# Two mixture-of-experts experts cut into half pairs, the first pair placed inside the routing of the last chunk, weights in a ring of three

## The chip, the core and the metric

The kernel runs on one core of a Trainium2 chip. The metric is the device time of one execution in microseconds (us). A core has TensorE (PE: matmuls and transposes through an identity), VectorE (DVE), ScalarE (ACT), GpSimd (POOL) and SyncE (SP), each with an instruction stream of its own that runs in order; they meet at semaphores only. DMA moves data between DRAM and the on-chip memory.

## The reference, cut to what matters

A gated linear attention over 2 batches of 768 tokens, then a token and channel mixer, then a mixture of experts. The last two stages are those that the change touches:

```python
# mixer, channel half: u is (2, 768, 384), w_ch1 384x1536, w_ch2 1536x384
x = u + np.maximum(u @ w_ch1, 0.0) @ w_ch2
# experts: E = 8, w1[e] 384x1024, w2[e] 1024x384
logits = x @ w_gate
local_gate = 1.0 / (1.0 + np.exp(-(x @ w_local)))
for s in range(S):            # in each batch
    fresh_e = argmax(logits[s])
    e = fresh_e if s == 0 or local_gate[s] < 0.5 else prev_e
    prev_e = e
    p = softmax(logits[s])
    out[s] = p[e] * (np.maximum(x[s] @ w1[e], 0.0) @ w2[e])
```

A token keeps the expert of the token before it where its local gate is 0.5 or more, so the choice is a chain over the sequence.

## The kernel before

Every float32 product is made of three matmuls (`split_mm`, lines 1094 to 1096): an operand is split into a rounded part, hi, and the rest, lo, and hi·hi, hi·lo and lo·hi are summed. ScalarE casts hi, VectorE subtracts to get lo (line 856 for the experts' weights, 933 for the mixer's hidden layer, 913 and POOL's 610 for the mixer's weights).

`schedule()` (line 72) writes out one list of steps, and each engine walks it and issues its share of each step, so the list is the order of the work on all engines. Attention steps are A, B, C, X; G and U are the token mixer; S1 and S2 are the channel mixer's two layers, for a block j of 384 hidden columns (4 of them) and a chunk ch of 384 tokens (4 of them, 2 in a batch); W and W2 split a block's weights; E splits one of 12 pieces of an expert's weights. A chunk whose S2 of the last block is done is routed: V turns its rows back (three transposes each, into `vrow`), L computes logits, TS, TC and T bring the choices across partitions and scan them (DVE lines 980 to 989 and 996 to 999), M gives each token its slot, and POOL scatters the chunk's three tiles of 128 rows into `sorted_rows` in DRAM by indirect DMA (line 644). An expert owns a region of `sorted_rows`, and a token's slot is its rank in that expert. F works out whether any expert has more than 256 rows.

The last chunk is routed when the mixer has ended. All tiles then have to land before expert 0 is read (ACT waits for `rows_out`, then `load_rows`, line 762). Meanwhile PE runs `keep_busy` (line 1089): 6 and then 20 matmuls of 512 columns whose result nobody reads. Then the experts run one after the other, 256 rows each: `x_transpose` (line 1298), `up` with the weights stationary and 256 rows moving (72 matmuls), `down` with 384 columns moving (48 matmuls); ACT and DVE split the next expert's weights beside it. SP's queue brings the weights into two raw slots, each expert's as two halves of 1536 KB (lines 486 and 489). POOL scatters each 128 finished rows to the output (line 659). At the end, PE, DVE, ACT and SP each look at N_OVER = 5 numbers, one after the other, and branch past an extra tile's code for each (PE: lines 1341 and 1342).

## Time and profile before

| what | value |
|---|---|
| runs (3) | 481.91, 483.55, 489.57 us; median 483.55 |
| the profiled execution | 480.72 us, its span 478.9 us |
| PE busy | 444.4 us, 93% of the span |
| VectorE, ScalarE, GpSimd busy | 272.0, 159.9, 79.2 us |
| mean granted TensorE clock | 0.972 of full speed |

The span is the time from the first to the last instruction; the execution has 1.8 us around it. A matmul's record is longer than its share of the engine, since matmuls are pipelined: its cost is the distance from one start to the next. Busy shares are averages over stages, so a change to one stage is read in that stage.

### The profile page before, as it was taken

The numbers are of one execution on the slowest core, as the hardware profiler recorded it, in microseconds if no ns is written. First come the engines' busy times: TensorE is split into PE (matmuls) and PEld (weight loads), VectorE is DVE, ScalarE is ACT, GpSimd is POOL, SyncE is SP. The second block draws the span as 40 slices with busy tenths as digits, with TensorE's granted clock in tenths as the row PEclk, the third lists the DMA queues.
The fourth block names the chain that finished last, engine by engine and source line by source line (L and its number), as shares of the span: only waits on it lengthen the run. The fifth ranks groups of instructions, "written<-read, shape, count | busy, mean of one in ns | idle before, by whom it ended". The sixth has DMA issues, their size and how long they took to land.

```text
span 478.9 us, 7748 instructions
## 1 busy us (share of the span) xinstructions
PE 444.4 (93%) x3046; PEld 430.9 (90%) x3046; DVE 272.0 (57%) x529; ACT 159.9 (33%) x315; POOL 79.2 (17%) x94
## 2 busy tenths in 40 slices
PE   4999899999999999998999999769999999999990
PEld 4998889999999899998999999548999999999990
DVE  7888553664846542463755556534385595595520
ACT  2223253132331112441253331511174474465310
POOL 2014220020220002003040100340011111121100
PEclk9999999999999999998999999887999999999996
DMA  9999215908063008701313016130627568551000
GB/s 148 198 255 174 53 49 168 214 18 165 3 148 100 0 1 330 295 3 51 99 51 99 1 18 247 50 110 7 213 96 232 202 219 263 188 189 59 30 17 20
DMA packets 76138, 57.27 MB, mean 120 GB/s; under 512 B 52402, under 2 KB 71630, under 8 KB 76096
## 3 DMA queue, kind: packets, MB, share of 16 engines
q1 hardware_dynamic: 72000, 48.80, 38.7%
q0 software_dynamic: 1792, 4.73, 2.6%
q10 hardware_dynamic: 2304, 3.16, 2.3%
q8 instruction: 28, 0.46, 0.4%
q14 instruction: 14, 0.11, 0.1%
HBM read 48.79 MB, written 8.68 MB: 120 GB/s over the span
## 4 chain that ended last, share of the span: by engine, by line
PE 81%; DVE 6%; DMA 4%; issue 3%; POOL 2%; ACT 1%; SPq 1%; POOLq 0%; ACTq 0%; DVEq 0%
PE bank L1094 21%; PE bank L1096 21%; PE bank L1095 21%; PE bank L1162 3%; PE bank L1111 3%; PE bank L1131 2%; PE bank L1158 2%; PE bank L1147 2%; PE bank L1249 1%; PE bank L1206 1%; PE bank L1298 1%; DMA sorted_rows<-vrow,idx_rows 1%; DMA qb<-in_q 1%; PE bank L1123 1%; POOL sorted_rows L644 1%
## 5 line engine op out<-in xcount | busy, mean ns | idle before, releaser
L933 DVE SCALAR_TENSOR_TENSOR hc_lo<-bank,hc_hi 128x384 fp32r<-128x384 f32 x48 | 26.6, 556 | 49.5 <-ACT hc_hi L733 49.5
L733 ACT ACTIVATE hc_hi<-bank 128x384 fp32r<-128x384 f32 x48 | 23.5, 491 | 90.3 <-PE bank L1096 89.6
L1094 PE MATMUL bank<-hc_hi,wc_hi 128*128 128x384 f32 x144 | 49.9, 346 | 2.2 <-ACT vrow L738 2.2
L1094 PE MATMUL bank<-ut_hi,wc_hi 128*128 128x384 f32 x144 | 49.5, 344 | 1.0 <-DVE vt L942 1.0
L1095 PE MATMUL bank<-hc_lo,wc_hi 128*128 128x384 f32 x144 | 49.0, 341 | 0.0
L1096 PE MATMUL bank<-hc_hi,wc_lo 128*128 128x384 f32 x144 | 48.9, 340 | 0.0
L1096 PE MATMUL bank<-ut_hi,wc_lo 128*128 128x384 f32 x144 | 48.3, 336 | 0.0
L1095 PE MATMUL bank<-ut_lo,wc_hi 128*128 128x384 f32 x144 | 48.3, 335 | 0.0
L942 DVE TENSOR_TENSOR vt<-bank,vt 128x384 f32<-128x384 f32 x48 | 25.9, 555 | 31.5 <-PE bank L1096 31.3
L774 ACT ACTIVATE hT_hi<-bank 128x512 fp32r<-128x512 f32 x32 | 19.1, 598 | 71.1 <-PE bank L1096 70.8
L1028 DVE SCALAR_TENSOR_TENSOR hT_lo<-bank,hT_hi 128x512 fp32r<-128x512 f32 x32 | 22.1, 691 | 28.5 <-ACT hT_hi L774 28.5
L659 POOL DMA_INDIRECT out_y<-y_out,dest x16 | 17.4, 1088 | 95.6 <-DVE y_out L1040 53.9
L856 DVE TENSOR_TENSOR expert_even_lo<-raw_expert,expert_even_hi 128x512 fp32r<-128x512 f32 x48 | 31.2, 687 | 0.9 <-ACT expert_even_hi L766 0.9
L856 DVE TENSOR_TENSOR expert_odd_lo<-raw_expert,expert_odd_hi 128x512 fp32r<-128x512 f32 x48 | 30.4, 683 | 0.9 <-ACT expert_odd_hi L766 0.9
L644 POOL DMA_INDIRECT sorted_rows<-vrow,idx_rows x12 | 15.2, 1268 | 89.1 <-DVE vrow L1010 60.0
L1094 PEld LDWEIGHTS bank<-hc_hi,wc_hi 128*128 128x128 f32 x144 | 27.6, 191 | 2.4 <-issue 2.3
L1094 PE MATMUL bank<-xT_hi,expert_even_hi 128*128 128x256 f32 x96 | 28.4, 295 | 1.2 <-DVE xT_lo L1033 1.2
L1094 PEld LDWEIGHTS bank<-ut_hi,wc_hi 128*128 128x128 f32 x144 | 27.1, 188 | 1.9 <-DVE vt L942 1.4
L1096 PE MATMUL bank<-xT_hi,expert_even_lo 128*128 128x256 f32 x96 | 28.1, 293 | 0.0
L1095 PE MATMUL bank<-xT_lo,expert_even_hi 128*128 128x256 f32 x96 | 28.1, 293 | 0.0
L1096 PEld LDWEIGHTS bank<-hc_hi,wc_lo 128*128 128x128 f32 x144 | 27.6, 192 | 0.0
L1095 PEld LDWEIGHTS bank<-hc_lo,wc_hi 128*128 128x128 f32 x144 | 27.6, 191 | 0.0
(181 smaller groups left out, 1149.9 us busy)
## 6 DMA issues: line engine op xcount, KB each, us to landing
raw_expert<-in_moe_w SPq DMA_DIRECT2D x16, 1536.0 KB, 7.6
route_sb<-in_moe_w_ch SPq DMA_DIRECT2D x10, 576.0 KB, 5.2
raw_late<-in_moe_w_ch SPq DMA_DIRECT2D x6, 576.0 KB, 4.7
sorted_rows<-yrow SPq DMA_DIRECT2D x16, 193.0 KB, 4.3
xg<-sorted_rows ACTq DMA_DIRECT2D x16, 193.0 KB, 3.7
ab<-in_alpha SPq DMA_DIRECT2D x12, 192.0 KB, 5.5
kb<-in_k SPq DMA_DIRECT2D x12, 192.0 KB, 5.1
qb<-in_q SPq DMA_DIRECT2D x12, 192.0 KB, 5.1
```

Source lines behind the costliest of these rows:

```text
L644: g.indirect_dma_start(sorted_rows, bass.IndirectOffsetOnAxis(ap=idx_rows[:, j:j + 1].bitcast(U32), axis=0), vrow[:, r, :], None).then_inc ...
L659: g.indirect_dma_start(out_rows, bass.IndirectOffsetOnAxis(ap=dest[:, j:j + 1].bitcast(U32), axis=0), y_out[h], None, bounds_check=NTOK - ...
L733: a.activation(hc[0][:, s[3], :], src[:, 0:TW], ACT.Relu).then_inc(mix_hi, 1)
L774: a.activation(hT_pair(hT[0], g), up_bank(q, g)[:, :].rearrange("p (m t) -> p m t", m=2), ACT.Relu).then_inc(hhi_ok, 1)
L856: ins = d.tensor_tensor(lo, whole, hi.bitcast(F32), ALU.subtract)
L933: ins = d.scalar_tensor_tensor(lo, src, 0.0, hi.bitcast(F32), ALU.max, ALU.subtract)
L942: d.tensor_tensor(tt, group_bank(g)[:, 0:TW], tt, ALU.add).then_inc(mix_dve, 1)
L1028: d.scalar_tensor_tensor(hT_pair(hT[1], g), up_bank(q, g)[:, :].rearrange("p (m t) -> p m t", m=2), 0.0, hT_pair(hT[0], g).bitcast(F32), A ...
L1094: mm(dst, left[0], right[0], start=start, stop=False)
L1095: mm(dst, left[0], right[1], start=False, stop=False)
L1096: return mm(dst, left[1], right[0], start=False, stop=stop)
L1111: last = tr(bank[bk][:, p * P:(p + 1) * P], src[n % 2][:, p * P:(p + 1) * P], ident[:])
```

## The change

Experts 0 and 1 are cut into halves of 128 rows. Pair 0 is the first half of both, pair 1 the second half of both (`row_of`). So that the first halves are complete after chunk 2, the rank carried from chunk 2 into chunk 3 is raised to at least 128 for these two experts (`held`); tokens of chunk 3 go to slot 128 and above, and rows that stay empty hold the padding written in advance. In a pair the rows are stationary and the weights move, 512 columns at a time (`tile_up_half`); the result is therefore turned back by four transposes a tile (`tile_turn`) before `tile_down`. Pair 0 is interleaved with the routing of chunk 3, and `keep_busy` is gone. The mixer's last two blocks now finish chunk 2 first, then chunk 3; V, L and T steps of the earlier chunks are spread between the mixer's groups; all 24 weight pieces of experts 0 and 1 are split inside the mixer, where 12 were. Weights lie in a ring of three slots, the lo part written over the raw one, and each half is loaded when the matmuls that read its slot are done. N_OVER is 6, and the branches at the end are nested, so that the first that isn't taken skips all; POOL reads its numbers later.

```diff
-N_OVER = (NTOK - 1) // PW
+EARLY = 2
+N_OVER = (NTOK - 1) // PW + 1
 REGION = NTOK + PW
...
+    def logits(ch):
+        return [("LR", ch, r) for r in range(RT)] + [("L", ch)]
...
-    c0, c1, c2, c3 = channel(1)
-    steps += [("W", NB)] + g + weight2(NB) + rows(0) + [("L", 0)] + u[:3] + turned(0) + u[3:] + [("M", 0)]
-    a, z = FB + 1, 2 * FB + KD + 4
-    steps += c0[:a] + rows(1) + [("L", 1)] + c0[a:z] + turned(1) + c0[z:] + [("M", 1)]
-    pieces = [("E", 0, c) for c in range(N_SPLIT)]
-    for x, after in ((c1, (0, 1, 6, 7)), (c2, (0, 1, 6, 7)), (c3, (1, 2, 3, 4))):
-        groups = [y for y in x if y[0] in ("S1", "S2")]
-        for n in after:
-            x.insert(x.index(groups[n]) + 1, pieces.pop(0))
-    assert not pieces
-    steps += c1 + c2
-    at = next(i for i, x in enumerate(c3) if x[0] == "S1" and x[2] == NCH - 1)
-    first, second = c3[:at], c3[at:]
-    steps += first + second[:1] + rows(2) + [("L", 2)] + second[1:3] + turned(2) + second[3:5] + [("M", 2)] + second[5:]
-    v = rows(3)
-    steps += [("L", 3), ("TS", 3), ("TC", 3)] + v[:2] + [("T", 3)] + v[2:] + [("M", 3), ("F", 0)]
-    steps += [("E", 1, c) for c in range(N_SPLIT)]
+    c0, c1 = channel(1)[:2]
+    l0, l1, l2 = logits(0), logits(1), logits(2)
+    v0, v1, v2, v3 = (rows(ch) for ch in range(NCH))
+    steps += [("W", NB), g[0], l0[0], g[1]] + weight2(NB) + l0[1:]
+    steps += [u[0], v0[0], u[1], v0[1]] + turned(0) + [u[2], v0[2]] + u[3:5] + [("M", 0)] + u[5:]
+    def behind(block, n, *extra):
+        groups = [y for y in block if y[0] in ("S1", "S2")]
+        at = block.index(groups[n]) + 1
+        block[at:at] = extra
+    behind(c0, 0, l1[0])
+    behind(c0, 1, l1[1])
+    behind(c0, 2, *l1[2:])
+    behind(c0, 5, *turned(1))
+    behind(c0, 6, v1[0])
+    behind(c0, 7, v1[1])
+    behind(c0, 8, v1[2], ("M", 1))
+    pieces = [("E", e, c) for e in range(EARLY) for c in range(N_SPLIT)]
+    for n in range(N_SPLIT):
+        behind(c1, n, pieces.pop(0))
+    steps += c0 + c1
+    def part(j, ch):
+        return [("S1", j, ch, f) for f in range(FB)] + [("S2", j, ch, i) for i in range(KD)]
+    last = NCH - 1
+    a, b, c, z = part(NB - 2, last - 1), part(NB - 1, last - 1), part(NB - 2, last), part(NB - 1, last)
+    w = 2 * NB - 1
+    for x in (a, b):
+        for n in (0, 1, 3, 4, 5):
+            behind(x, n, pieces.pop(0))
+    behind(a, FB - 1, ("W", w))
+    for f in range(FB):
+        behind(a, FB + f, ("W2", w, f))
+    behind(c, 0, *l2)
+    behind(c, 1, v2[0], *turned(2))
+    behind(c, 2, v2[1])
+    behind(c, 3, ("M", 2))
+    behind(c, 4, v2[2])
+    behind(z, 2, *pieces)
+    steps += a + b + c + z
+    def pair(kind, q):
+        return [(kind, q, i, g) for i in range(2) for g in range(2)]
+    up, turn, down = (pair(x, 0) for x in ("UP", "TURN", "DOWN"))
+    steps += [("XT", 0, 0), ("XT", 0, 1)] + logits(last) + [up[0], ("TS", last), ("TC", last), v3[0], ("T", last)] + v3[1:]
+    steps += [up[1], ("M", last), up[2], ("F1",), up[3], ("F2",)] + turn + [("E", EARLY, c) for c in range(N_SPLIT // 2)]
+    steps += down[:3] + [("XT", 1, 0), ("XT", 1, 1), down[3]]
+    up, turn, down = (pair(x, 1) for x in ("UP", "TURN", "DOWN"))
+    rest = [("E", EARLY, c) for c in range(N_SPLIT // 2, N_SPLIT)]
+    steps += up[:3] + [turn[0]] + rest[0:2] + [up[3], turn[1]] + rest[2:4] + turn[2:] + rest[4:]
+    steps += down[:3] + [("XT", 2, 0), ("XT", 2, 1), down[3]]
...
+        slots = [expert(0, 0, 2 * EXPERT), expert(1, EXPERT, 3 * EXPERT), expert(2, third, third + EXPERT)]
...
+            whole, at[0] = take(f"expert{i}_raw", EXPERT), raw_at
+            lo, at[0] = take(f"expert{i}_lo", EXPERT, F32R), hi_at
+            hi, at[0] = take(f"expert{i}_hi", EXPERT, F32R), off
...
+            return bank[(4, 3, 3, 4)[2 * q + h] if q < EARLY else 5 + (2 * q + h + 1) % 3]
...
+            return h * REGION + q * P if q < EARLY else q * REGION + h * P
...
+            sp.wait_ge(mix_ready, number[("S1", NB - 2, NCH - 1, FB - 1)] + 1)
+            for ch in range(NCH - 1):
+                sp.wait_ge(rows_out[ch], 16 * RT)
+            load_rows(0)
+            sp.wait_ge(mix_ready, number[("S2", NB - 1, NCH - 1, KD - 1)] + 1)
+            load_up(2)
+            sp.wait_ge(rows_out[NCH - 1], 16 * RT)
+            load_rows(1)
+            for h in range(2):
+                sp.wait_ge(xg_in[1][h], 16)
+            load_down(2)
+            sp.wait_ge(yrow_ok, 2)
+            sp.wait_ge(meta_ok, 2)
+            load_rows(2)
+            sp.wait_ge(w2_in[2], 16)
+            sp.wait_ge(tile_up, tile_no(1, 0, 1) + 1)
+            load_up(3)
+            sp.wait_ge(w_in[3], 16)
+            sp.wait_ge(tile_up, tile_no(1, 1, 1) + 1)
+            load_up(4)
+            sp.wait_ge(w_in[4], 16)
+            sp.wait_ge(y2_ok, 3)
+            load_down(3)
+            sp.wait_ge(w2_in[3], 16)
+            sp.wait_ge(y2_ok, 4)
+            load_down(4)
+            for e in range(5, E):
+                sp.wait_ge(w2_in[e - 1], 16)
+                sp.wait_ge(up_ok, up_no(e - RING, KF // 2 - 1) + 1)
+                load_up(e)
+                sp.wait_ge(w_in[e], 16)
+                sp.wait_ge(y2_ok, 2 * (e - RING) + 2)
+                load_down(e)
 
...
+            put(g.memset(held[0:EARLY, :], float(P)))
...
-                    link(d.tensor_copy(carry[:, 2 * ch + 1:2 * ch + 2], ranks[:, TW - 1:TW]))
+                    if ch == NCH - 2:
+                        link(d.tensor_tensor(carry[:, 2 * ch + 1:2 * ch + 2], ranks[:, TW - 1:TW], held, ALU.max))
+                    else:
...
+                if q == E - 3:
+                    pool.wait_ge(plan_ok, 4)
+                    owners = [pool.value_load(over_i[0:1, o:o + 1], min_val=0, max_val=E) for o in range(N_OVER)]
...
+                elif kind == "UP":
+                    _, q, i, g = s
+                    act.wait_ge(tile_up, tile_no(q, i, g) + 1)
+                    a.activation(hh[i][:, g * 512:(g + 1) * 512], bank[tile_bank(q, i, g)][:, :],
+                                 ACT.Relu).then_inc(tile_relu, 1)
+                elif kind == "TURN":
+                    _, q, i, g = s
+                    act.wait_ge(tile_T, tile_no(q, i, g) + 1)
+                    a.copy(tile_hT(hT[0], i, g),
+                           bank[tile_bank(q, i, g)][:, :].rearrange("p (m t) -> p m t", m=4)).then_inc(tile_hi, 1)
...
+            def tile_up_half(q, i, g):
+                b = tile_bank(q, i, g)
+                if q == 0 and b in MIX:
+                    wait_drained(pe, number[("V", NCH - 1, 2 * i + g - 1)])
+                if q == 1 and (i, g) == (0, 0):
+                    pe.wait_ge(plan_ok, 4)
+                    pe.wait_ge(w_ok, NCH)
+                    pe.wait_ge(tile_lo, 4)
+                pe.wait_ge(xT_ok, 2 * q + i + 1)
+                pe.wait_ge(split_ok, i + 1)
+                _, hi, lo = slots[i]
+                for k in range(KD):
+                    cols = slice(k * F + g * 512, k * F + (g + 1) * 512)
+                    last = split_mm(bank[b][:, :], [x[:, k, i * P:(i + 1) * P] for x in xT], (hi[:, cols], lo[:, cols]),
+                                    k == 0, k == KD - 1)
+                last.then_inc(tile_up, 1)
+            def tile_turn(q, i, g):
+                pe.wait_ge(tile_relu, tile_no(q, i, g) + 1)
+                for m in range(4):
+                    o = g * 512 + m * P
+                    last = tr(bank[tile_bank(q, i, g)][:, m * P:(m + 1) * P], hh[i][:, o:o + P], ident[:])
+                last.then_inc(tile_T, 1)
+            def tile_down(q, i, g):
+                if g == 0:
+                    pe.wait_ge(yrow_ok, 2) if q else pe.wait_ge(rows_ok, NCH)
+                pe.wait_ge(tile_lo, tile_no(q, i, g) + 1)
+                _, hi, lo = slots[i]
+                for m in range(4 * g, 4 * g + 4):
+                    cols = slice(KD * F + m * D, KD * F + (m + 1) * D)
+                    last = split_mm(y_bank(q, i)[:, 0:D], [x[:, m, i * P:(i + 1) * P] for x in hT],
+                                    (hi[:, cols], lo[:, cols]), m == 0, m == KF - 1)
+                if g:
+                    last.then_inc(y2_ok, 1)
...
-            keep_busy(20)
-            pe.wait_ge(plan_ok, 4)
-            pe.wait_ge(rows_ok, NCH)
-            for n in range(len(groups) - len(MIX), len(groups)):
-                wait_drained(pe, n)
-            x_transpose(0)
-            for q in range(E):
+            for q in range(EARLY, E):
                 up(q)
                 if q + 1 < E:
-                    x_transpose(q + 1)
+                    x_transpose(q + 1, 0)
+                    x_transpose(q + 1, 1)
                 down(q, 0)
                 down(q, 1)
-            for o in range(N_OVER):
-                e = pe.value_load(over_i[0:1, o:o + 1], min_val=0, max_val=E)
-                with pe.If(e < E):
-                    x_transpose(E + o)
+            pe.wait_ge(plan_ok, 4)
+            with ExitStack() as used:
+                for o in range(N_OVER):
+                    e = pe.value_load(over_i[0:1, o:o + 1], min_val=0, max_val=E)
+                    used.enter_context(pe.If(e < E))
+                    x_transpose(E + o, 0)
+                    x_transpose(E + o, 1)
                     up(E + o)
                     down(E + o, 0)
                     down(E + o, 1)
...
```

PE at the end of the mixer, before: `hc` and `wc` are the mixer's hidden layer and weights, `wgl` the gate's, `xg` an expert's rows.

```order
L1096 MATMUL bank<-hc_hi,wc_1_lo 128x384
L1249 MATMUL bank<-wgl,vt 128x9 x9
L1258 MATMUL bank<-ident,route_sb 8x128 x3
L1233 MATMUL bank<-ident,vt 128x128 x6
L1266 MATMUL bank<-ident,route_sb 8x128 x3
L1233 MATMUL bank<-ident,vt 128x128 x3
L1089 MATMUL bank<-expert_even_hi 128x512 x6
L1281 MATMUL bank<-sum_and_each,route_sb 128x9 x3
...
L1089 MATMUL bank<-expert_even_hi 128x512 x20
L1298 MATMUL bank<-ident,xg_112 128x128 x3
L1298 MATMUL bank<-ident,xg_113 128x128 x3
```

The same place now (`expert_hi` is moving, `xT` stationary, `hh` the hidden rows to be turned):

```order
L1225 MATMUL bank<-hc_hi,wc_1_lo 128x384
L1237 MATMUL bank<-ident,xg_109 128x128 x3
L1237 MATMUL bank<-ident,xg_110 128x128 x3
L1456 MATMUL bank<-wgl,vt 128x9 x9
L1223 MATMUL bank<-expert_hi,xT_hi 128x512
L1224 MATMUL bank<-expert_lo,xT_hi 128x512
...
L1225 MATMUL bank<-expert_hi,xT_lo 128x512
L1466 MATMUL bank<-ident,route_sb 8x128 x3
L1440 MATMUL bank<-ident,vt 128x128 x3
L1474 MATMUL bank<-ident,route_sb 8x128 x3
L1440 MATMUL bank<-ident,vt 128x128 x6
L1223 MATMUL bank<-expert_hi,xT_hi 128x512
```

The rows of `keep_busy` (L1089) are gone. An expert's first matmuls come behind the logits of chunk 3, and each step of the routing (L1466, L1440, L1474, and further on L1483) stands between two groups of nine.

VectorE in the mixer's second block of the second batch, before (`vt` is the mixer's output, `expert_..._lo` a weight piece):

```order
L933 SCALAR_TENSOR_TENSOR hc_lo<-bank,hc_hi 128x384
L856 TENSOR_TENSOR expert_even_lo<-raw_expert,expert_even_hi 128x512
L933 SCALAR_TENSOR_TENSOR hc_lo<-bank,hc_hi 128x384
L942 TENSOR_TENSOR vt<-bank,vt 128x384 x3
L933 SCALAR_TENSOR_TENSOR hc_lo<-bank,hc_hi 128x384
L856 TENSOR_TENSOR expert_even_lo<-raw_expert,expert_even_hi 128x512
L913 TENSOR_TENSOR wc_0_lo<-raw_late,wc_0_hi 128x384
L933 SCALAR_TENSOR_TENSOR hc_lo<-bank,hc_hi 128x384
L856 TENSOR_TENSOR expert_even_lo<-raw_expert,expert_even_hi 128x512
L913 TENSOR_TENSOR wc_0_lo<-raw_late,wc_0_hi 128x384
```

And now:

```order
L1077 SCALAR_TENSOR_TENSOR hc_lo<-bank,hc_hi 128x384
L978 TENSOR_TENSOR expert_lo<-expert_raw,expert_hi 128x512
L1077 SCALAR_TENSOR_TENSOR hc_lo<-bank,hc_hi 128x384
L978 TENSOR_TENSOR expert_lo<-expert_raw,expert_hi 128x512
L1086 TENSOR_TENSOR vt<-bank,vt 128x384
L978 TENSOR_TENSOR expert_lo<-expert_raw,expert_hi 128x512
L1086 TENSOR_TENSOR vt<-bank,vt 128x384
L978 TENSOR_TENSOR expert_lo<-expert_raw,expert_hi 128x512
```

A weight piece stands behind each of the block's groups, where it stood behind two in six.

SP's queue for the weights and rows of the experts, now:

```order
L571 DMA xg_109<-sorted_rows 128x386 [waits rows_out1,rows_out2,rows_out0,mix_ready]
L571 DMA xg_110<-sorted_rows 128x386
L561 DMA expert_raw<-in_moe_w 128x3x1024 [waits mix_ready]
L571 DMA xg_111<-sorted_rows 128x386 [waits rows_out3]
L571 DMA xg_112<-sorted_rows 128x386
L565 DMA expert_raw<-in_moe_w 128x8x384 [waits xg_in11,xg_in10]
L571 DMA xg_109<-sorted_rows 128x386 [waits meta_ok,yrow_ok]
L571 DMA xg_110<-sorted_rows 128x386
L561 DMA expert_raw<-in_moe_w 128x3x1024 [waits tile_up,w2_in2]
L561 DMA expert_raw<-in_moe_w 128x3x1024 [waits tile_up,w_in3]
L565 DMA expert_raw<-in_moe_w 128x8x384 [waits y2_ok,w_in4]
L565 DMA expert_raw<-in_moe_w 128x8x384 [waits y2_ok,w2_in3]
```

The first rows (`xg_109`, `xg_110`) wait for the scatters of chunks 0 to 2 alone; the next ones for chunk 3's. Every half of a weight waits for the half before it to have landed, and for the matmuls of the expert whose slot it takes.

## Rows read from the trace of the kernel before

**Rows 1.** Stretches: us; busy of PE, PEld, DVE, ACT, POOL; granted clock; DMA share; GB/s.

```profile
220.00:230.00 10.00, 9.76 (x47) 9.79 (x48) 3.70 (x9) 1.97 (x7) 0.43 (x1) 0.83 0.01 2
...
299.56:324.84 25.28, 16.00 (x80) 12.36 (x80) 12.05 (x42) 9.22 (x19) 9.92 (x10) 0.82 0.24 79
```

**Rows 2.** The chain of waits from 285 us on: start, us, what.

```profile
299.59 0.57 DVE vt L942
300.20 2.19 PE bank L1249 x18
...
302.65 0.80 PE bank L1258 x3
...
304.73 0.65 PE bank L1266 x3
...
316.46 2.70 DMA sorted_rows<-vrow,idx_rows
...
319.66 3.07 DMA xg<-sorted_rows
...
353.43 0.66 PE bank L1298 x6
...
371.06 0.65 PE bank L1298 x6
```

**Rows 3.** Timeline of PE at the very end: start, us, the last matmul.

```profile
467.14 0.34 PE L1096 MATMUL bank<-expert_odd_hi,hT_lo 128*128 128x384 f32 x1
```

**Rows 4.** Timeline of PE: 21 matmuls in a row, 256 columns.

```profile
331.10 0.28 PE L1095 MATMUL bank<-xT_lo,expert_even_hi 128*128 128x256 f32 x1
...
333.50 0.28 PE L1094 MATMUL bank<-xT_hi,expert_even_hi 128*128 128x256 f32 x1
```

**Rows 5.** Timeline of PE: 17 matmuls in a row, 384 columns.

```profile
289.88 0.34 PE L1095 MATMUL bank<-ut_lo,wc_hi 128*128 128x384 f32 x1
...
292.65 0.34 PE L1096 MATMUL bank<-ut_hi,wc_lo 128*128 128x384 f32 x1
```

**Rows 6.** PE, who waited for whom, 170 to 325 us: total, times, longest.

```profile
PE bank L1094 <- ACT vrow L738: 2.2, 1, 2.2
```

**Rows 7.** Timeline of DVE: the scans of a chunk, and a piece in the mixer.

```profile
232.93 0.99 DVE L980 TENSOR_TENSOR_SCAN route_sb<-route_sb,bank 8x384 f32<-8x384 f32 x1
...
236.38 0.18 DVE L999 TENSOR_TENSOR route_sb<-route_sb 128x24 f32<-128x24 f32 x1
...
239.88 0.56 DVE L933 SCALAR_TENSOR_TENSOR hc_lo<-bank,hc_hi 128x384 fp32r<-128x384 f32 x1 [1.22 <-ACT hc_hi L733]
240.38 0.69 DVE L856 TENSOR_TENSOR expert_even_lo<-raw_expert,expert_even_hi 128x512 fp32r<-128x512 f32 x1
```

**Rows 8.** Timeline of POOL: scatters of chunks 1 and 3, the block split.

```profile
238.94 0.98 POOL L644 DMA_INDIRECT sorted_rows<-vrow,idx_rows  x1 [18.51 <-DVE vrow L1010]
...
241.49 0.96 POOL L644 DMA_INDIRECT sorted_rows<-vrow,idx_rows  x1 [0.30 <-issue]
...
311.74 4.42 POOL L644 DMA_INDIRECT sorted_rows<-vrow,idx_rows  x1 [0.30 <-issue]
```

**Rows 9.** Tile wc_lo: min/median/max ns, first and last start.

```profile
L913 DVE TENSOR_TENSOR wc_lo<-route_sb,wc_hi x15: 546/549/2723, 64.7 to 196.0; 128x384 fp32r<-128x384 f32 x15
...
L610 POOL TENSOR_TENSOR wc_lo<-raw_late,wc_hi x3: 2618/2670/2677, 217.8 to 262.8; 128x1152 fp32r<-128x1152 f32 x3
```

**Rows 10.** Line L486, the w1 half of an expert; landing min/median/max.

```profile
L486 SPq DMA_DIRECT2D raw_expert<-in_moe_w x8: 368/368/3964, 180.5 to 413.1; - x8
...
DMA to landing us min/median/max: 6.4/7.3/16.9
```

**Rows 11.** Line L1342, PE's branches at the end, ns as before.

```profile
L1342 PEldq COMPARE_BRANCH  x5: 358/2450/2760, 465.1 to 475.8; - x5
```

**Rows 12.** Line L194, the end of each engine's stream.

```profile
L194 POOLq DRAIN  x1: 2423/2423/2423, 472.5 to 472.5; - x1
L194 PEldq DRAIN  x1: 73/73/73, 478.6 to 478.6; - x1
```

343 lines of the change are left out of this document (185 added, 158 removed).

## The prediction

> **What bounds the kernel now.** I read the stretches first, then the chain of waits, then single engines around the places that the diff touches. TensorE is the bound: where the mixer and the experts run, its matmuls follow each other without a gap, at 0.120 us for 256 columns (20 steps in 2.40 us, [rows 4]) and 0.173 us for 384 (16 steps in 2.77 us, [rows 5]). An expert takes 17.63 us from one transposition of rows to the next [rows 2], which is 72 x 0.120 + 48 x 0.173 + 0.66 = 17.6, so nothing but matmuls is in it. The one large hole lies between the two: the mixer's last output is added at 299.59 and the first matmul of expert 0 comes at the end of the stretch at 324.84 [rows 1, 2]. In these 25.3 us VectorE and ScalarE are busy for 12.1 and 9.2 us; the chain runs through logits (2.19 us), the transposes and scans, three scatters, a landing of 2.70 us and the load of rows of 3.07 us [rows 2]. PE's 16.0 busy us there are mostly `keep_busy`. A second loss stands at the end: the last matmul starts at 467.14 [rows 3], and the span ends at 478.9.
>
> **Term 1, the join.** The sum runs from the end of the mixer (299.59) to the last matmul: 467.14 - 299.59 = 167.6 us before. What PE has to do there afterwards:
> - Two pairs. The weights move now, in 36 matmuls of 512 columns a pair. The trace has no clean row of 512; from 256 to 384 columns the step is 0.053 us, so 512 is estimated at 0.226, and 36 of them at 8.15 us. (The same columns cost 72 x 0.120 = 8.64 as 256.) `tile_down` is unchanged, 48 x 0.173 = 8.3. Turning back is new: 16 transposes a pair, at 0.66/6 = 0.11 us each [rows 2] 1.8 us. Together 18.2 a pair, 36.4 for both.
> - Rows brought in and turned for pair 0, pair 1 and expert 2: 3 x 0.66 = 2.0.
> - Routing of chunk 3: logits 2.2; from the first transposes at 302.65 to the end of the last at 304.73 + 0.65 are 2.7 us [rows 2], partly at the lower clock (0.82 over the stretch [rows 1]), with one V, the slots and the plan's matmuls still to add. 2.8 to 4.2, I take 3.0, since the engine will be busy around them.
> - Six experts: 6 x 16.95 + 5 x 0.66 = 105.0.
>
> The sum is 148.6. Then the waits. Take the mixer's end as 0. Pair 0's rows need only chunk 2's scatters: chunk 2's slots are asked for after two of the six groups of the block before the last, so 1.6 us for the last output group of that block, 9.4 us for the last block (54 x 0.173) and about 1 us of small work follow, 12 us. Against it stand 0.8 us for the slots, about 1 on VectorE, three scatters of 1.27 [rows 8], 2.7 to land and 3.1 to load plus half a microsecond for the second half: 11.9. That is a tie; I put 0.5 us on it. Chunk 3's own chain runs beside pair 0: logits done at 2.9, scans (3.63 us, [rows 7]) from about 6, slots at 9.9, scattered and landed at about 16.5, loaded at 20.3. PE asks for these rows only at 22.4, after eight groups of pair 0 and half its `tile_down`, so 2 us of slack. ScalarE and VectorE then have 0.6 and 0.7 us per turned tile, while PE spends 0.44 on turning it: the first is ready when the fourth is turned, and another 0.5 us is allowed. 149.6 us, so **18.0 us less**.
>
> `keep_busy` costs nothing to drop while real matmuls stand in its place; if they don't, the clock falls, which is a rival below. The ring's transfers are hidden on these numbers: halves take 7.3 us (median) [rows 10], one after the other from 29 (pair 1 has read expert 0's w1): ten halves end at about 105, and expert 7's pieces are wanted from 114 on. Expert 3 has its second half at 52 and is wanted at 61.
>
> **Term 2, the end.** PE's stream ends at 478.6, GpSimd's with a drain from 472.5 that takes 2.42 us, at 474.9 [rows 12]. PE is late because of five branches, up to 2.76 us each [rows 11]. With nested branches it takes one. Even that one at its longest comes before 474.9, since the first was met at 465.1, ahead of the last matmuls. GpSimd's end is next: **3.7 us less**. The bound below is nothing, if the one branch that jumps over six bodies costs as much as five. The Trainium skill, Runtime: NRT & Kernel Launch, section Instruction fetch mechanics, holds that a taken branch out of the window that is being read ahead forces a fetch of its target; by it the price goes by taken branches, of which one is left.
>
> **Term 3, the mixer.** Chunk 1's V steps used to wait 2.2 us on copies into `vrow` [rows 6], behind chunk 0's scatters; they now come some 15 us later, and the wait goes. Behind it the granted clock was 0.83 over 10 us [rows 1], another 1.7 us. That is 3.9 gained. New waits: the scans of chunk 2 (3.63 us on VectorE) now stand ahead of the third `hc_lo` of the block, on which the second output group waits for its bank; they start some 7 us into the block, that `hc_lo` is done at 11.2, and PE is there at 9.0: 2.2 us. Chunk 1's scans do the same in a looser place, 1.0. In block 1 of the second batch all twelve pieces of expert 0 are on VectorE: 12 x 0.69 + 12 x 0.56 + 3 x 0.55 [rows 7, 9] = 16.6 us of the block's 18.7 us, in order. It just fits, but bank by bank it comes late by about 1.0. Block 3's weights are first used 4.7 us after their step begins, where they had 14: 0.5 of hi, 1.15 of cast, 2.67 on GpSimd [rows 9] make 4.4, so 0.5 us allowed. In sum 4.7 lost, **0.8 us more**. From both sides: no new wait at all is -3.9, every new one doubled +5.5.
>
> **Sum.** 478.9 - 18.0 - 3.7 + 0.8 = 458.0 us of span, with the 1.8 us around it 459.8 profiled. Before, the profiled 480.72 lies 1.2 us under the lowest run and 2.8 under the median of 483.55; I add 1.2, as one run (489.57) pulls the three apart: **461 us**, 4.7% less.
>
> **A rule against the change.** The longest VectorE subtraction for the mixer's weights took 2.72 us where the median is 0.55 [rows 9], and one row of GpSimd's own subtraction lasts 2.67: they seem to exclude each other. The Trainium skill, SBUF — State Buffer, section "Who interferes with whom", says that a VectorE instruction with two SBUF inputs contends with a GpSimd instruction that reads SBUF, and that the second to issue blocks until the first is done. The pieces of experts 0 and 1 are such instructions, and 24 of them lie in the mixer now beside two of GpSimd's block splits. As a mechanism of this kernel it is rival B.
>
> **The rivals.**
> - **B, VectorE comes late in the mixer.** For it: 16.6 of 18.7 us, and the 2.72 us row. Each of the two splits (2.67 us) can hold VectorE once, nearly all of which reaches PE in a block without slack: 5.3 us, and 467. Against it: pieces stood near such splits before, and the piece rows beside them take 0.69.
> - **C, the second rows are late.** A scatter of chunk 3 took 4.42 us for a usual 0.96 [rows 8], 3.5 us over; with 2 us of slack PE would wait 1.5, and a lower clock in a stretch full of small matmuls, as before (0.82 over 25 us, [rows 1]), costs up to 4.5. Together 5: 466. Against it: that scatter had six pieces of VectorE and GpSimd's own register loads beside it, and both stand later now.
> - **D, the overlap isn't had.** If the first rows come only with chunk 3's (a queue or semaphore that the order doesn't show), the hole of 25 us stays, with nothing real in it; the end still gains 3.7, turning costs 3.6 and the wider matmuls give back 1.0: 478.9 - 3.7 + 2.6 + 0.8 + 3.0 = 481.6. The order speaks against it: SP's first row loads wait for chunks 0 to 2 only.
> - **E, the ring is the bound: slower than before.** SP waits for each half to land before it issues the next. Ten halves from 29 on must be in by about 132, so it decides from 10.3 us a half. The longest landing was 16.9 us [rows 10]; at that, the last half is in at 198, and expert 7's second layer can't begin before: about 60 us late, 520. At 12.6 us a half the kernel is level with before. Against it: 16.9 us is with four halves in flight at once, and one at a time they took 7.3.
> - **F, the mixer gains and loses nothing new**: -3.9 instead of +0.8, 4.7 less: 456.
>
> **Chances.** Forecast 0.57, B 0.15, C 0.10, F 0.09, D 0.04, E 0.02, and 0.03 for what I don't see. The forecast's own range is 457 to 465. To leave out no more than 2 in 10 it has to reach F, B and C: 454 to 469. A measurement of this kernel tells about 2% from no change, which is 473.9. Faster by over 2%: all but D, E and a part of the unseen, 0.92; within 2% 0.05; slower by over 2% 0.03.
>
> **What would show it.** Term 1: from the last mixer matmul to the last matmul 149 to 151 us, no wait on `xg` over 1 us, matmuls of 512 columns at 0.22 to 0.23. Term 2: PE's drain ahead of GpSimd's. Term 3: no wait on `vrow`, new waits on `hc_lo` in the blocks with scans. B would show as pieces of over 1 us and PE waiting for `hc_lo`; C as a wait on `xg` for pair 1 and a clock under 0.9 after the mixer; E as ScalarE waiting for a weight. The prediction is wrong as a whole if an expert runs over 256 rows, since an extra tile then follows the last expert with nothing beside it. With the reference's inputs expert 0 has 72 rows after three chunks and 18 in the last, so 128 + 18, and the largest expert has 250.

## The result, and the profile after

The changed kernel takes 460.89 us (median of four runs, 459.72 to 462.01) against 482.73 us for the kernel before on the same chip: a ratio of 0.9565, with a 95% interval of 0.9513 to 0.9616. It is 4.4% faster. The ratios here and below leave out the executions, such as the 489.57 us among those of before, that are more than 1.5% above the lowest of their kernel with a lower granted clock. The profiled execution took 459.86 us, with a span of 458.0 us and a mean granted TensorE clock of 0.993; before, it was 480.72, 478.9 and 0.972.

| stretch of the profiled execution | before | after | difference | predicted |
|---|---|---|---|---|
| up to the end of the mixer | 299.59 | 299.60 | 0.0 | +0.8 |
| end of the mixer to the last matmul | 167.55 | 150.35 | -17.2 | -18.0 |
| last matmul to the end of the span | 11.8 | 8.05 | -3.7 | -3.7 |
| span | 478.9 | 458.0 | -20.9 | -20.9 |

**The join.** This is the chain of waits of the changed kernel from the mixer's end on; it answers to [rows 2]. The columns are start, length (both us) and what ran.

```profile
299.76 0.66 PE bank L1237 x6
300.41 2.17 PE bank L1456 x18
304.79 0.33 PE bank L1466 x3
305.12 0.33 PE bank L1440 x3
305.44 0.34 PE bank L1474 x3
305.88 1.01 DVE route_sb L1124
307.05 0.94 DVE route_sb L1128
308.19 0.62 DVE route_sb L1136
308.86 0.83 PE bank L1483 x6
...
314.64 0.60 PE bank L1263 x4
...
323.20 0.66 PE bank L1237 x6
```

Line 1237 turns rows of tokens for an expert. Before, its first such step came 22.3 us after the mixer, behind the whole routing; now it is the first thing after the mixer (299.60 on the engine's own timeline), then come the logits of chunk 3 (line 1456), and the scans that used to leave PE without real work (lines 1124 to 1136) have pair 0's matmuls beside them. The stretches show it; the row of columns holds for every table of stretches below.

```profile
core 0: us, PE busy (x) PEld busy (x) DVE busy (x) ACT busy (x) POOL busy (x), PEclk, DMA share, GB/s
237.00:256.00 19.00, 19.00 (x112) 18.97 (x111) 16.55 (x28) 11.62 (x23) 2.69 (x1) 1.00 0.19 70
280.00:290.00 10.00, 7.89 (x40) 7.09 (x38) 4.50 (x15) 1.34 (x3) 0.00 (x0) 0.83 0.00 0
299.60:320.00 20.40, 19.92 (x125) 16.62 (x124) 12.57 (x43) 9.78 (x21) 4.12 (x7) 1.00 0.37 126
```

In the last of the three PE is busy for 19.92 of 20.40 us at the full clock, where the 25.3 us of [rows 1] had 16.0 busy us, mostly in matmuls that nobody reads, at 0.82. The second, 280 to 290, holds the largest new wait of the mixer. These are rows of the table of PE's waits (line that waited, what it waited for, us in total, times, longest):

```profile
PE bank L1223 <- DVE hc_lo L1077: 2.1, 1, 2.1
PE bank L1413 <- DVE ut_lo L1074: 1.7, 2, 0.9
PE bank L1440 <- DVE hc_lo L1077: 1.0, 1, 1.0
PE bank L1483 <- DVE route_sb L1136: 0.3, 1, 0.3
PE bank L1223 <- DVE hT_lo L1049: 0.2, 1, 0.2
```

The 2.2 us on `vrow` of [rows 6] is gone. The first three rows are waits on VectorE in the mixer, beside the scans of chunks 2, 0 and 1 (one of the two waits on `ut_lo`, 0.8 us, stands before 200 us and was there before the change); the last two are all that PE waits for in the join.

**The price of 512 columns**, from PE's timeline in pair 0 (start, length, matmul with its stationary and moving operand):

```profile
302.44 0.48 PE L1223 MATMUL bank<-expert_hi,xT_hi 128*128 128x512 f32 x1
302.76 0.39 PE L1224 MATMUL bank<-expert_lo,xT_hi 128*128 128x512 f32 x1
...
303.92 0.40 PE L1223 MATMUL bank<-expert_hi,xT_hi 128*128 128x512 f32 x1
```

From the second to the last row are five steps in 1.16 us, 0.232 each; over 27 in a row, from 325.78 to 332.08, it is 0.233. The first row, behind the small matmuls of the logits, takes 0.32 to the next start. The records are longer than the steps since matmuls overlap.

**The end.** PE's last matmul and the drains that close three engines' streams (line 234), to be set beside [rows 3, 12]; in the drain rows the times after the colon are the durations in ns, then the starts:

```profile
449.95 0.34 PE L1225 MATMUL bank<-expert_hi,hT_lo 128*128 128x384 f32 x1
```

```profile
L234 PEldq DRAIN  x1: 73/73/73, 451.7 to 451.7; - x1
L234 DVEq DRAIN  x1: 63/63/63, 451.9 to 451.9; - x1
L234 POOLq DRAIN  x1: 2423/2423/2423, 455.3 to 455.3; - x1
```

PE is done 3.6 us before GpSimd's drain begins, where before it came 6.1 us behind it.

### The profile page after: what moved, and what is told of

Read it like the earlier page. It is cut to its first block, busy times and chain, and to the rows that moved or that the text cites. A ratio compares the mean times of both kernels' runs of the same rounds, so it can differ in the third digit from the quotient of the medians.

```text
span 458.0 us, 7580 instructions
## 1 busy us (share of the span) xinstructions
PE 435.7 (95%) x2980; PEld 419.8 (92%) x2980; DVE 271.5 (59%) x529; ACT 164.0 (36%) x323; POOL 75.1 (16%) x96
## 4 chain that ended last, share of the span: by engine, by line
PE 83%; DVE 7%; DMA 3%; issue 2%; ACT 1%; POOL 1%; SPq 1%; ACTq 0%; DVEq 0%; POOLq 0%
PE bank L1223 22%; PE bank L1225 21%; PE bank L1224 21%; PE bank L1369 4%; PE bank L1338 3%; PE bank L1318 3%; PE bank L1365 2%; PE bank L1354 2%; PE bank L1456 2%; DMA xg<-sorted_rows 1%; DMA qb<-in_q 1%; PE bank L1413 1%; PE bank L1237 1%; PE bank L1330 1%; DVE route_sb L1124 1%
## 5 line engine op out<-in xcount | busy, mean ns | idle before, releaser
L978 DVE TENSOR_TENSOR expert_lo<-expert_raw,expert_hi 128x512 fp32r<-128x512 f32 x96 | 63.6, 699 | 1.6 <-ACT expert_hi L901 1.6
L1223 PE MATMUL bank<-expert_hi,hT_hi 128*128 128x384 f32 x128 | 43.8, 342 | 0.2 <-DVE hT_lo L1049 0.2
L1225 PE MATMUL bank<-expert_hi,hT_lo 128*128 128x384 f32 x128 | 43.1, 337 | 0.0
L1224 PE MATMUL bank<-expert_lo,hT_hi 128*128 128x384 f32 x128 | 43.1, 336 | 0.0
L1225 PE MATMUL bank<-xT_hi,expert_lo 128*128 128x256 f32 x144 | 40.5, 281 | 0.0
L1224 PE MATMUL bank<-xT_lo,expert_hi 128*128 128x256 f32 x144 | 40.5, 281 | 0.0
L1223 PE MATMUL bank<-xT_hi,expert_hi 128*128 128x256 f32 x144 | 40.5, 281 | 0.0
L901 ACT CAST expert_hi<-expert_raw 128x512 fp32r<-128x512 f32 x60 | 33.2, 627 | 1.9 <-issue 1.9
L905 ACT ACTIVATE hT_hi<-bank 128x512 fp32r<-128x512 f32 x24 | 14.4, 599 | 47.3 <-PE bank L1225 47.1
L1176 DVE SCALAR_TENSOR_TENSOR hT_lo<-bank,hT_hi 128x512 fp32r<-128x512 f32 x24 | 16.6, 690 | 19.3 <-ACT hT_hi L905 19.2
```

The source lines that it names most:

```text
L901: a.copy(hi, whole).then_inc(e_hi, 1)
L905: a.activation(hT_pair(hT[0], g), up_bank(q, g)[:, :].rearrange("p (m t) -> p m t", m=2), ACT.Relu).then_inc(hhi_ok, 1)
L978: ins = d.tensor_tensor(lo, whole, hi.bitcast(F32), ALU.subtract)
L1176: d.scalar_tensor_tensor(hT_pair(hT[1], g), up_bank(q, g)[:, :].rearrange("p (m t) -> p m t", m=2), 0.0, hT_pair(hT[0], g).bitcast(F32), A ...
L1223: mm(dst, left[0], right[0], start=start, stop=False)
L1224: mm(dst, left[0], right[1], start=False, stop=False)
```

## The experiments

All edits are to the changed kernel unless the text says "before". `e1`, `e4`, `e6` and `e7` are one execution each, the profiled one, so they are read by their stages.

### The end: branches flat or nested

`e1_flat_pe` puts TensorE's six branches back one after the other:

```diff
-            with ExitStack() as used:
-                for o in range(N_OVER):
-                    e = pe.value_load(over_i[0:1, o:o + 1], min_val=0, max_val=E)
-                    used.enter_context(pe.If(e < E))
+            for o in range(N_OVER):
+                e = pe.value_load(over_i[0:1, o:o + 1], min_val=0, max_val=E)
+                with pe.If(e < E):
```

> The changed kernel with one thing undone: TensorE's branches at the end stand one after the other again (six), while the other engines keep theirs nested. Theory (term 2: the span ended with TensorE's branches, then with GpSimd's drain): in the kernel before, five took 14.4 us from 464.2 to 478.6. The first now comes at 447.0; six at 3.2 us less the first's shorter one give an end near 464.5, so a span of about 464.7 against 458.0, +6.7 us. Rival (the end was bound by the last scatter all along, and the gain of 3.7 us came from elsewhere): span 458, within 1 us.

It took 466.88 us, and from the last matmul to the end were 15.2 us instead of 8.05. The branches and the drains of that kernel:

```profile
L1514 PEldq COMPARE_BRANCH  x6: 358/2522/2830, 447.8 to 462.2; - x6
L234 PEldq DRAIN  x1: 73/73/73, 464.7 to 464.7; - x1
L234 POOLq DRAIN  x1: 2422/2422/2422, 455.5 to 455.5; - x1
```

GpSimd ends where it did, and PE alone ends 13 us later than with nested branches (464.7 for 451.7); the span pays the 7.1 of it that stick out. `e2_before_nested_pe` makes the opposite edit in the kernel before, with TensorE's five branches nested and nothing else:

> The kernel before with one part of the change: TensorE's five branches at the end are nested, nothing else. Theory (term 2): TensorE's stream ends ahead of GpSimd's drain, the span falls from 478.9 to about 475.2, -3.7 us or 0.8%. Rival (one branch over all bodies costs as much as five): no change. A second rival: VectorE's or ScalarE's own flat branches are next, then less than 3.7; VectorE's ended at 472.5, so they shouldn't be.

It took 478.32 us (477.11 to 481.66), a ratio of 0.9922 with 0.9891 to 0.9954: 3.8 us. The profiled execution is the longest of the six, so only its end is read: the last matmul starts at 471.63 and the span ends at 479.9, 8.3 us later for 11.8 before, because now GpSimd ends last:

```profile
L194 PEldq DRAIN  x1: 73/73/73, 473.2 to 473.2; - x1
L194 DVEq DRAIN  x1: 17/17/17, 476.8 to 476.8; - x1
L194 POOLq DRAIN  x1: 2423/2423/2423, 477.2 to 477.2; - x1
```

This edit alone gives 3.5 us in the profile and 3.8 between the medians, so the 3.7 of the change belong to the branches and not to the new order. The Trainium skill, Runtime: NRT & Kernel Launch, section Instruction fetch mechanics, says that a taken branch out of the window that is read ahead forces a fetch of its target. The rows agree in part. The queue for instructions, on the page of the profile (packets, MB, share), has three more packets with six flat branches than with nested ones, first `e1`, then the changed kernel:

```profile
q8 instruction: 29, 0.48, 0.4%
q8 instruction: 26, 0.43, 0.4%
```

Before, it has 28 with five flat branches and 26 in `e2`. Five taken branches fewer end PE 13.0 us earlier, 2.6 each with the load of its number. But one of the six took 0.36 us, so not every taken branch pays, and the one that is left when they are nested takes 3.71, more than any flat one.

### The join: is it the interleaving, and what was `keep_busy` worth

`e4_routing_first` keeps the pairs but lets chunk 3's routing run first and pair 0 after it:

```diff
-    steps += ... logits(last) + [up[0], ("TS", last), ("TC", last), v3[0], ("T", last)] + v3[1:]
-    steps += [up[1], ("M", last), up[2], ("F1",), up[3], ("F2",)] + turn + [...]
+    steps += ... logits(last) + [("TS", last), ("TC", last), v3[0], ("T", last)] + v3[1:]
+    steps += [("M", last), ("F1",), ("F2",)] + up + turn + [...]
```

> The changed kernel without the overlap of pair 0's first layer with the routing of chunk 3: logits, transposes, slots and plan come first, then the four groups of nine matmuls. Theory (term 1: the matmuls of pair 0 cover the scans and the plan's steps): TensorE waits for the scans (about 3.5 us) and for the plan's steps (about 1.7), so +5 to +6 us, and if the granted clock falls in that gap another 1.7 to 3.4: span 463.5 to 467. Rival (the landing of chunk 3's rows is what bounds the join, and the order ahead of it is free): within 1 us of 458.0, with a wait on xg for pair 1 in the changed kernel, which its trace would have to show.

It took 468.47 us. From the mixer's end to the last matmul were 159.1 us for 150.35, 8.8 more. PE's waits and one stretch of that kernel:

```profile
PE bank L1237 <- DMA xg<-sorted_rows: 2.2, 1, 2.2
PE bank L1483 <- DVE route_sb L1136: 2.0, 1, 2.0
PE bank L1501 <- DVE route_sb L1164: 1.3, 1, 1.3
```

```profile
300.00:310.00 10.00, 6.48 (x48) 5.29 (x46) 7.08 (x30) 2.83 (x7) 0.00 (x1) 0.73 0.45 157
```

PE is busy for 6.48 us of ten. The granted clock is at half of full speed for 10.2 us, from 304.5; PE is busy for 6.87 of them, and a step of 512 columns takes 0.43 us there for 0.233, so the lower clock costs about 3.4 us, an estimate. With it the three waits, 5.5 us for the changed kernel's 0.5, make the 8.8. So pair 0's matmuls between the routing steps do two things, they fill the scans' time and they leave no gap behind which the clock falls. The 2.2 us on `xg` don't belong to them: that wait stands near 380 us, for an expert's rows, and the changed kernel itself has it in some executions, as a later part shows. The interleaving is worth the other 6.6.

`e5_before_no_busy` takes the 26 idle matmuls out of the kernel before:

```diff
-                        keep_busy(6)
...
-            keep_busy(20)
```

> The kernel before without keep_busy, nothing else. The prediction put the removal at nothing as long as real matmuls stand in its place. Theory: with nothing in its place TensorE does almost nothing from 306 to 322 us, the granted clock stays at 0.50 for longer behind it, and the experts' first matmuls run at half speed for up to 3.4 us more: 0 to +2 us, up to 0.4%. Rival: keep_busy itself delays the slots' matmuls of the last chunk, and without it the kernel is up to 1 us faster.

It took 482.22 us (480.31 to 488.62, ten runs), a ratio of 1.0017 with 0.9989 to 1.0044. No difference can be measured, and one of more than 2.1 us is excluded. The mean granted clock of the executions in the ratio is lower without it, 0.96 for 0.97 at the median, so the idle matmuls did keep the clock up for longer, and it bought no time that shows. Nothing of the gain that can be measured comes or goes with `keep_busy`.

### The mixer: what the scans' place costs

In `e3_late_scans` the scans (`turned`) of all three early chunks stand one or more groups later, so that the sums which PE waits for are ahead of them on VectorE:

```diff
-    steps += [u[0], v0[0], u[1], v0[1]] + turned(0) + [u[2], v0[2]] + u[3:5] + [("M", 0)] + u[5:]
+    steps += [u[0], v0[0], u[1], v0[1], u[2], v0[2]] + turned(0) + u[3:] + [("M", 0)]
-    behind(c0, 5, *turned(1))
-    behind(c0, 8, v1[2], ("M", 1))
+    behind(c0, 8, v1[2], *turned(1))
+    behind(c0, 10, ("M", 1))
-    behind(c, 1, v2[0], *turned(2))
-    behind(c, 2, v2[1])
+    behind(c, 1, v2[0])
+    behind(c, 2, v2[1], *turned(2))
```

> The changed kernel with the scans of chunks 0, 1 and 2 (TS, TC, T) moved behind one more group of the mixer, and the slots of chunks 0 and 1 one to two groups later, so that the third lo part of a block is subtracted ahead of the scans. Theory (term 3: the scans on VectorE stand ahead of a lo part on which TensorE waits for its bank): the waits of 2.1, 1.7 and 1.0 us go, span 453.5 to 455, -3 to -4.5 us (0.7 to 1%). Rival: the slots come too late for pair 0's rows or the wait only moves to the next bank; span 457 to 459, and TensorE shows a wait on xg or on hc_lo of about the same size.

It took 455.27 us (453.94 to 456.35), a ratio to before of 0.9443 (0.9399 to 0.9487). The first rows are turned at 293.90 for 299.60, 5.7 us earlier, which is the sum of the wait of chunk 2's scans (2.1), the lower clock behind it (1.7), chunk 1's wait (1.0) and one of the two on `ut_lo` (0.9). The stretch from 280 to 290 in that kernel:

```profile
280.00:290.00 10.00, 9.91 (x59) 9.34 (x58) 5.30 (x17) 2.05 (x5) 2.91 (x3) 1.00 0.17 61
```

9.91 busy us for 7.89, and a clock of 1.00 for 0.83. In the join 1.7 us were given back, in a wait that the changed kernel's first profile doesn't have (SP's and ScalarE's issues, then PE's row):

```profile
359.24 0.37 SPq L565 DMA_DIRECT2D expert_raw<-in_moe_w  x1
359.40 0.85 ACTq L897 DMA_DIRECT2D xg<-sorted_rows  x2
```

```profile
367.89 0.55 PE L1237 MATMUL bank<-ident,xg 128*128 128x128 f32 x3 [1.85 <-DMA xg<-sorted_rows]
```

SP issues a half of an expert's weights, 1536 KB, and 0.16 us later ScalarE asks for two tiles of rows, 193 KB each. The rows take over 8 us, and PE waits 1.85. These are the landing times of all loads of rows, first in this kernel and then in the changed one:

```profile
DMA to landing us min/median/max: 2.4/3.6/8.1
```

```profile
DMA to landing us min/median/max: 2.4/3.7/6.4
```

The distance between the two issues doesn't decide: with 0.10 us in the changed kernel (the 6.4) and 0.23 in `e11` nothing waited, while `e4` waited with 0.63 and `e10`, below, with 0.84.

`e9_late_chunk2` moves only chunk 2's scans, the last pair of lines of the diff above, and was run on one chip with a second run of the changed kernel (`e10_changed_again`).

> The changed kernel with the scans of chunk 2 alone moved behind the third hc_lo of their block. Theory: of the 5.7 us by which the late scans brought pair 0's rows forward, 2.1 were this wait and 1.7 the granted clock that fell behind it (3.4 us at half), 1.0 and 0.9 the waits of chunks 1 and 0. So pair 0's first transposes come 3.8 us earlier than at 299.6, at about 295.8, and the time is 0.6 to 0.8% under the changed kernel's. Rival: the fall of the clock has another cause and stays; then 2.1 us, 297.5.

> The changed kernel once more, beside the two after it on one chip, so that they can be set against each other: 0.9565 of before within its interval.

`e9` took 456.75 us (456.04 to 461.11), a ratio of 0.9507 (0.9470 to 0.9543); `e10` 461.51 (461.19 to 462.47) and 0.9587 (0.9563 to 0.9612). The first rows are turned at 296.25, 3.35 us earlier than in the changed kernel and near the 3.8 of the wait and the clock together; with the wait alone it would have been 297.5. The stretch, and behind it the same one of `e1`:

```profile
280.00:290.00 10.00, 9.90 (x61) 9.24 (x59) 6.58 (x18) 1.92 (x5) 2.88 (x3) 1.00 0.12 41
280.00:290.00 10.00, 7.88 (x49) 7.26 (x48) 5.56 (x17) 1.34 (x3) 0.35 (x1) 1.00 0.00 0
```

So the lower clock at this place goes with the gap: none of the five profiles without it lost the clock there. The gap isn't sufficient: `e1` and `e6` have the same 2.1 us (`e6` at 288.7) and kept the full clock, while the changed kernel in both its profiles, `e4` and `e7` lost it. What decides between the two isn't shown. `e1` also prices the fall: from the first weight piece to the first rows turned it takes 60.85 us (238.29 to 299.14) for the changed kernel's 62.35, 1.5 us less. `e10`'s profile has the wait for rows too, in the changed kernel with no edit:

```profile
PE bank L1237 <- DMA xg<-sorted_rows: 1.6, 1, 1.6
```

Its join takes 152.06 us for the 150.35 of the first profile. The changed kernel itself therefore has that wait in some executions, which would fit its first four runs, two at 459.8 and two at 462.0 with the same granted clock (0.992 to 0.994); only one of the first two has a profile, so this isn't shown. Of the nine profiles whose loads aren't held back, five have the wait: `e3`, `e4`, `e6`, `e7` and `e10`, with 1.6 to 2.2 us and longest landings of 7.9 to 8.5 us. In the other four no load of rows took over 6.4.

### The wait for rows: load them ahead of the half

`e8_rows_ahead` is `e3` with one more wait: from expert 5 on SP issues the second half of an expert's weights only when the rows of the expert before have landed.

```diff
                 sp.wait_ge(y2_ok, 2 * (e - RING) + 2)
+                for h in range(2):
+                    sp.wait_ge(xg_in[(e - 1) % 2][h], 16 * ((e - 1) // 2 + 1))
                 load_down(e)
```

> The kernel with the late scans, and one wait more on SP's queue: from expert 5 on, a weight's second half is issued only when the rows of the expert before it have landed. In the run with late scans one load of rows was issued 0.16 us behind such a half and took 8.1 us, and TensorE waited 1.9 us for it. Theory (rows and a 1536 KB half share the DMA engines, and both are released by the same finished expert): the wait of 1.9 us goes, the ring has 3 us to give, span 452 to 452.5, 0.4% below the run with late scans. Rival: the ring has no such slack, and ScalarE or TensorE waits for a weight later on: 454 or more.

It took 454.92 us (454.01 to 457.88), a ratio of 0.9469 (0.9441 to 0.9498). The wait for rows is gone from its profile, yet it is level with `e3`, and the expected 452 to 452.5 was missed; the clock fell once in its join, at 298.6 for 3.4 us. The two were therefore run again on one chip:

> The late scans once more: 0.944 to 0.946 of before, and about 1% under the changed kernel on the same chip.

> Late scans and rows ahead of the weight's half, once more. In its first run the wait on xg of 1.9 us was gone, but the granted clock fell once in the join (3.4 us at half, 1.7 us lost), and the median was level with the late scans. Theory (the wait was a matter of 0.16 us between two issues, that fall a matter of where in time the stretch of small matmuls lies; neither comes every time): within 0.4% of the late scans, on either side. Rival (the wait is in every run and the fall isn't): 0.3 to 0.5% under the late scans.

`e11`, late scans alone, took 457.84 us (455.05 to 463.33), 0.9482 (0.9448 to 0.9515). `e12`, with the rows ahead, took 454.85 (453.75 to 457.99), 0.9435 (0.9411 to 0.9459). Both profiles have a stretch near the start that costs more than the wait in question. This is `e11`'s:

```profile
50.00:60.00 10.00, 9.26 (x51) 9.07 (x52) 3.94 (x9) 1.05 (x3) 2.06 (x2) 0.57 0.11 21
```

At half the clock for 10.2 us, in the attention stage, in code that no edit touched, it delays all behind it: the first weight piece is split at 239.34 instead of `e3`'s 235.07. Neither of the two profiles has the wait for rows. The edit does to the loads what it was made for: with it the longest lands in 4.7 us in `e8` and 4.6 in `e12`. Whether that gains time is open: the ratio is 0.9469 against `e3`'s 0.9443 across two sets of runs, and 0.9435 against 0.9482 in one, with intervals that overlap. A wait of some 1.9 us in five of nine profiles is 1 us on average, 0.2%, an estimate, and less than these runs can tell.

### VectorE's slack in block 1

`e6_pieces_twice` does the subtraction of each of expert 0's twelve pieces twice:

```diff
                 elif kind == "E":
+                    if s[1] == 0:
+                        whole, hi, _ = weight_pieces(*s[1:])
+                        dve.wait_ge(e_hi, s[2] + 1)
+                        d.tensor_tensor(weight_pieces(1, s[2])[1], whole, hi.bitcast(F32), ALU.subtract)
                     split_piece(*s[1:])
```

> The changed kernel with each of the twelve weight pieces in block 1 of the second batch subtracted a second time into a place that is free then: 12 x 0.69 = 8.3 us more on VectorE, the output is the same. In the changed kernel no wait for VectorE shows in this block, though the prediction allowed 1.0 us. Theory (term 3, 16.6 us of work in 18.7): 2.1 us of slack are gone, VectorE comes about 6 us late and TensorE with it, and the granted clock may fall: span 463 to 467. Rival B's opposite (VectorE has far more room than the durations of its rows say, since they overlap): span within 2 us of 458.

It took 467.28 us, which lies within what was expected, but not for the reason given. 4.4 us of the difference had come before the block, 10.2 us at half the clock at 51.4 in the attention stage; another 1.8 was a wait for rows in the join. From the first piece to the first rows turned were 64.04 us against the changed kernel's 62.35. The fair comparison is `e1`, which like this one has chunk 2's gap without the clock's fall: 60.85, so 3.2 us more. The block in that kernel:

```profile
241.60:260.40 18.80, 16.67 (x92) 15.36 (x91) 18.74 (x32) 10.44 (x21) 2.95 (x1) 1.00 0.04 14
```

VectorE is busy for 18.74 of 18.80 us, and only now does PE lose 2.1 us. 8.3 us of added work cost about 3.2, of which 2.1 show as waits. The block holds more than the 2.1 us of slack that its sum (16.6 of 18.7) leaves, since work of VectorE can run over into the groups behind.

### The ring's threshold

`e7_ring_twice` loads every half of experts 3 to 7 twice, one after the other, so that each slot takes twice as long to fill (`load_down` gets the same lines):

```diff
             def load_up(e):
+                if e > 2:
+                    sp.dma_start(..., w1_src[e]).then_inc(again, 16)
+                    times[0] += 1
+                    sp.wait_ge(again, 16 * times[0])
                 sp.dma_start(..., w1_src[e])...
```

> The changed kernel with every half of a weight of experts 3 to 7 loaded twice, one after the other, so that a half costs some 14.4 us. Rival E's rule (ten halves from 330 on, one at a time; the ring decides from 10.3 us a half): the last half lands at about 330 + 145 = 475, its six pieces are split in 4 to 5 us, the second layer takes 8.3 and the end 8.0, so a span of 494 to 500, and ScalarE waits for weights in every expert. Against it (the ring has more slack than the sum says, or loads overlap other work): under 480.

It took 504.28 us, above what was expected. The first and the last of its twenty loads, of 6.9 us each, and PE's largest wait:

```profile
333.47 0.38 SPq L563 DMA_DIRECT2D expert_raw<-in_moe_w  x1
...
464.49 0.37 SPq L576 DMA_DIRECT2D expert_raw<-in_moe_w  x1
```

```profile
PE bank L1234 <- issue: 30.4, 4, 12.6
```

```profile
370.00:384.00 14.00, 5.33 (x26) 5.36 (x27) 5.24 (x9) 4.00 (x8) 2.18 (x2) 0.51 0.76 250
```

The last half lands at about 471.5 and the last matmul starts at 494.5, 23 us later. `down` of expert 7 alone is 8.3 us. The rest is `up` of expert 7, 8.6 us, and 4.9 for the split (`up` starts at 476.39), with some 1.3 more for the clock, at half until about 479.3: `up` already waits for all twelve pieces, those of the second half too. In the stretch shown, around one of these waits, PE is busy for 5.33 of 14 us and the granted clock is 0.51, so the matmuls behind a wait are slow as well. Here the late ring cost more than its own delay.

## Why the prediction came out as it did

Forecast was 461 us, measured 460.89. Where the gain comes from was right in all three terms; the sizes were less good than the sum. The join gained 0.8 us less than forecast and the mixer lost 0.8 less, and that these cancel to the tenth is luck. So is the median to the tenth: it lies between two pairs of runs 2 us apart.

**Term 1, the join.** 150.35 us for 149.6 predicted. The 512-column step, estimated by going on from 256 and 384 columns, is 0.233 us, not 0.226, which makes 0.5 us over 72 of them. Of the 1.0 us of waits that was allowed, half on pair 0's rows and half on the turned tiles, 0.5 was met: 0.3 on the scans' result and 0.2 on the first turned tile. **The 0.5 us for pair 0's rows was a miss**: they are asked for at 295.48 and turned at 299.60 with no wait. 148.6 of work, 0.5 for the wider step and 0.5 of waits make 149.6; the other 0.75 us lie between the mixer's end and expert 2's first matmul (344.97). Group by group, the matmuls of the pairs' two layers take 17.6 and 17.0 us for 16.3 and 16.6, the logits and the routing's small ones 4.7 for 5.2, and turning and rows what was put down. So the layers are 1.7 over. 0.5 of it is the step; 0.8 is a term that the sum lacks, since the first matmul behind other work takes about 0.09 us more than its step (0.32 for 0.233 above), nine times in the two pairs; 0.4 stays without a name. SP's two rows for the pairs (start, length of the issue) are:

```profile
295.48 0.81 SPq L571 DMA_DIRECT2D xg<-sorted_rows  x2
316.10 0.80 SPq L571 DMA_DIRECT2D xg<-sorted_rows  x2
```

Loads of rows take 3.7 us at the median in this kernel. For pair 0 they have 4.1 us, which is as close as it was worked out, on the good side. Pair 1's are used at 323.20, so they have 7.1 us and some 3.4 of slack, where 2 had been worked out (the 22.4 us there is after three of pair 0's four `tile_down` groups, not half of them, as the kernel has it): rival C was farther off than thought, and neither its slow scatter nor its clock came. Rival D, no overlap, is excluded by the first of the two rows (its 481.6 us hold 3.0 that it doesn't account for). `e4` shows how much of the 17.2 us needs pair 0 between the routing steps and not merely ahead of expert 2: 6.6, its clock and waits included.

**Missed, loads of rows beside a half.** The prediction held that a wait on `xg` of over 1 us would speak against term 1. `e10`, the same kernel, has one of 1.6 us, and no rival named it: the sum prices one load of rows, at 3.1 us, and beside a half one took up to 8.5.

**Term 2, the end.** As worked out, and shown by two edits that do nothing else (`e1` +7.1, `e2` -3.5 in their profiles). Only the one branch that is left was under-sized, 3.71 us for at most 2.76, and it is hidden behind GpSimd.

**Term 3, the mixer.** +0.8 was predicted and 0.0 measured, and the 0.0 is a sum of items some of which were missed. Up to the first piece of expert 0 the kernel is 3.1 us ahead (237.25 for 240.38), and from there to the mixer's end it loses 3.1 again. A clock at half for 3.4 us is put at 1.7 here, as in the prediction; `e1` puts it at 1.5.

- The 3.9 us behind `vrow`, wait and clock, came as foreseen: in the changed kernel the granted clock is full from 200 to 237.
- Chunk 2's scans cost 2.1 (2.2 predicted) and chunk 1's 1.0 (1.0 predicted).
- **Missed, chunk 0's scans:** behind them PE waits 0.9 us for `ut_lo`. The prediction hadn't named that wait.
- **Missed, the old waits:** two waits of 0.5 us on `hc_lo` and one of 0.2 on the scans were in the kernel before and are gone.
- **Missed, block 1:** 1.0 us was put down for lateness bank by bank. PE has no gap there, 19.00 of 19.00 us busy in the stretch 237 to 256 above. `e6` shows why: VectorE's work runs over into the next groups.
- **Missed, block 3's weights:** 0.5 was put down, and there is no such wait.
- **Missed, the clock:** behind the 2.1 us gap it was at half from 284.5 for 3.4 us, 1.7 us lost. The prediction credited 1.7 to the wait that goes and didn't charge it to the wait that comes. `e9` shows that this fall goes when the gap goes.

Behind the first piece the items close: 2.1 and 1.7 lost, 0.5 and 0.2 gained are 3.1. Ahead of it they make 3.9 and 0.5 gained and 1.9 lost, 2.5 of the 3.1; 0.6 stays without a name. The 1.5 us of waits that didn't come and the 1.2 of old ones that went hide the 2.6 that hadn't been foreseen: the term was near partly by luck.

**Rival B.** Its mechanism is in the trace, twice. VectorE's pieces in block 1 on its timeline, and GpSimd's split:

```profile
240.37 0.69 DVE L978 TENSOR_TENSOR expert_lo<-expert_raw,expert_hi 128x512 fp32r<-128x512 f32 x1
...
242.41 2.30 DVE L978 TENSOR_TENSOR expert_lo<-expert_raw,expert_hi 128x512 fp32r<-128x512 f32 x1
```

```profile
241.48 2.69 POOL L726 TENSOR_TENSOR wc_lo<-raw_late,wc_hi 128x1152 fp32r<-128x1152 f32 x1 [7.18 <-ACT wc_hi L837]
```

The piece that begins while GpSimd's subtraction runs takes 2.30 us for 0.69. Beside GpSimd's next one (259.71 to 262.39) a subtraction of the mixer's weights on VectorE that begins at 261.17 takes 1.63 us for 0.55. The Trainium skill, SBUF — State Buffer, section "Who interferes with whom", holds that the second of two such instructions to issue blocks until the first is done; the piece's end at 244.71 is 0.54 us behind GpSimd's at 244.17, and the trace agrees. Of the 5.3 us that the rival charged to PE nothing arrived: VectorE's 1.6 and 1.1 us more fitted in, with PE busy for 19.00 of 19.00 us from 237 to 256 and 24.00 of 24.00 from 256 to 280. The error was to hand an engine's delay on to PE in full where the buffers between them hold some.

**Rival E.** The ring is hidden: a half lands in 7.1 us at the median. The page of the profile has it in its list of DMA issues (count, KB each, median us to landing):

```profile
expert_raw<-in_moe_w SPq DMA_DIRECT2D x16, 1536.0 KB, 7.1
```

But the threshold was wrong. The prediction wants expert 7's second half by about 132 us after the mixer, where expert 7 begins, and ties it to the second layer. Its `up` waits for all twelve pieces, and the split of the half takes 5 us first (4.9 in `e7`), so it is wanted by 127: ten halves from 29 to 127 make about 9.8 us a half, an estimate, and not 10.3. `e7` ran at 13.8 a half, beyond either, and shows the wait of `up`, not the threshold's exact place. What the ring does cost is small and comes from the side: loads of rows that start beside a half.

**What beats both kernels.** The late scans, with rows ahead or without, are the fastest versions: 0.9443 and 0.9482 of before without, 0.9469 and 0.9435 with, against 0.9565 and 0.9587 of the changed kernel, so 1 to 1.6% under it. The lower interval of the changed kernel's two (0.9513 to 0.9616) lies above those of `e3`, `e8` and `e12`, and on one chip `e10`'s (0.9563 to 0.9612) lies above `e11`'s (0.9448 to 0.9515).

## What to carry to other kernels

A stage that runs on other engines was hidden here by cutting the next stage's work so that a part of it needs only the early data. Of the gap of 25.3 us 17.2 were gained, with the order on each engine's queue worked out as well; the rest is PE's own share of the routing and the new turning. Where a long step is put into a full block, put it behind the small step that TensorE waits for, and charge a new gap with the clock that may fall behind it, as one credits it to a gap that goes. At the end of a kernel look for branches and drains: here 3.7 us lay in them, and one edit took them. Before a half of the weights is issued next to a small load that TensorE will want soon, price that load from such a row and not from its median.

## What the runs showed of the hardware that was not expected

- A compare-and-branch on TensorE at the end of the stream takes 2.5 us at the median of six, with one of 0.36, and 3.71 us where it is the only one (3.61 in `e2`, 3.55 in `e10`). Five fewer of them ended PE's stream 13 us earlier.
- The granted clock fell to half behind one gap of 2.1 us in four of the six profiles with that gap, for 3.4 us in three and 6.8 in `e7`. In the attention stage it was at half for 3.4 us in `e1` and `e2`, for 10.2 in `e6`, `e11` and `e12`, and not at all in eight others, in code that is the same in all kernels; between `e3` and `e11`, one kernel, that is 4.3 us.
- A load of 193 KB of rows takes 3.7 us at the median of the changed kernel. The later of two of them behind a 1536 KB load took 6.4 us there and 8.1 in `e3` and `e10`; with the second half held back (`e8`, `e12`) the longest is 4.7.
- One 128x512 subtraction on VectorE takes 2.30 us instead of 0.69 beside GpSimd's.
